# Attention with two experts stages on one core: one compact transpose of the local probabilities, spread by ScalarE; pooled probabilities normalised by GpSimd; key spans loaded whole with their zeros

**Profile.** How to read it: one execution, slowest core, us unless ns; L and a number is a source line. 1 busy time by engine, 2 the same in 40 slices (tenths; PEclk the granted TensorE clock), 3 DMA queues, 4 the chain that set the end, 5 groups by cost and what they waited for, 6 DMA issues and landing times.

```text
span 1091.2 us, 14966 instructions
## 1 busy us (share of the span) xinstructions
PE 1060.7 (97%) x6322; PEld 819.7 (75%) x6322; DVE 497.8 (46%) x860; ACT 336.9 (31%) x757; POOL 122.0 (11%) x91
## 2 busy tenths in 40 slices
PE   7899898999999999999999999999999999999998
PEld 4666543777788778877888788878887888788887
DVE  5999631854353335334533444344434443344331
ACT  5777422412232223222322232123212322232110
POOL 5665010100020002000200020002000200010000
PEclk8999998899999999999999999999999999999999
DMA  8777989400220022002100211020102020001111
GB/s 301 267 263 271 361 341 393 154 1 1 77 78 0 1 77 77 1 1 77 63 15 1 78 29 49 1 77 8 71 1 78 0 78 0 1 1 39 39 49 49
DMA packets 14674, 94.59 MB, mean 87 GB/s; under 512 B 2064, under 2 KB 2448, under 8 KB 10128
## 3 DMA queue, kind: packets, MB, share of 16 engines
q1 hardware_dynamic: 13744, 81.06, 19.8%
q10 hardware_dynamic: 864, 12.58, 3.0%
HBM read 88.92 MB, written 4.72 MB: 86 GB/s over the span
## 4 chain that ended last, share of the span: by engine, by line
PE 87%; DVE 7%; ACT 3%; DMA 2%; issue 1%; SPq 0%; ACTq 0%; DVEq 0%
PE banks L1300 25%; PE banks L1302 24%; PE banks L1301 24%; PE banks L1262 6%; DVE plT L747 2%; DMA ring4b<-in_wts 2%; PE banks L1244 1%; PE banks L1179 1%; ACT pd L550 1%; DVE xT L758 1%; PE banks L1199 1%; PE banks L1037 1%; DVE stat L721 1%; ACT pd L534 1%; DVE pl L714 1%
## 5 line engine op out<-in xcount | busy, mean ns | idle before, releaser
L1300 PE MATMUL banks<-w_hi,h_hi 128*128 128x512 f32 x1152 | 456.7, 396 | 0.0
L1302 PE MATMUL banks<-w_hi,h_lo 128*128 128x512 f32 x1152 | 452.0, 392 | 0.0
L1301 PE MATMUL banks<-w_lo,h_hi 128*128 128x512 f32 x1152 | 449.8, 390 | 0.0
L934 DVE SCALAR_TENSOR_TENSOR h_lo<-banks,h_hi 128x512 fp32r<-128x512 f32 (+1 forms) x320 | 203.7, 637 | 472.5 <-ACT h_hi L675 472.5
L675 ACT ACTIVATE h_hi<-banks 128x512 fp32r<-128x512 f32 (+1 forms) x320 | 177.6, 556 | 607.5 <-PE banks L1262 607.5
L1300 PEld LDWEIGHTS banks<-w_hi,h_hi 128*128 128x128 f32 x1152 | 216.7, 188 | 57.7 <-issue 11.7
L1302 PEld LDWEIGHTS banks<-w_hi,h_lo 128*128 128x128 f32 x1152 | 216.4, 188 | 51.3
L1301 PEld LDWEIGHTS banks<-w_lo,h_hi 128*128 128x128 f32 x1152 | 216.8, 188 | 46.8
L502 POOL TENSOR_TENSOR w_lo<-ring,w_hi 128x512 fp32r<-128x512 f32 x32 | 49.6, 1568 | 767.3 <-ACT w_hi L668 766.8
L1262 PE MATMUL banks<-cT,tst 128*128 128x512 f32 (+1 forms) x320 | 120.7, 379 | 0.9 <-DVE h_lo L934 0.9
L958 DVE SCALAR_TENSOR_TENSOR acc<-banks,prob,acc 128x512 f32<-128x512 f32 x126 | 93.5, 742 | 18.2 <-PE banks L1302 18.2
(11 more groups left out here) (151 smaller groups left out, 559.6 us busy)
## 6 DMA issues: line engine op xcount, KB each, us to landing
ring<-in_wts SPq DMA_DIRECT2D x16, 2048.0 KB, 8.1
ring4b<-in_wts SPq DMA_DIRECT2D x6, 2048.0 KB, 15.4
ring4a<-in_wts ACTq DMA_DIRECT2D x4, 2048.0 KB, 9.1
ring4a<-in_wts SPq DMA_DIRECT2D x4, 2048.0 KB, 11.9
vwin<-in_vwin SPq DMA_DIRECT2D x16, 384.0 KB, 6.1
in_b<-in_vq SPq DMA_DIRECT2D x8, 587.0 KB, 4.0
out<-acc SPq DMA_DIRECT2D x18, 256.0 KB, 2.0
ring<-in_wts ACTq DMA_DIRECT2D x2, 2048.0 KB, 11.3
```

Of the source, the lines that this page charges most:

```text
L934: e.scalar_tensor_tensor(out=h_lo[:, g % 2, f, 0:w], in0=z_bank(g, f)[:, 0:w], scalar=0.0, in1=h_hi[:, g % 2, f, 0:w], op0=ALU.max, op1=AL ...
L1300: e.matmul(b[:, :], h_hi[:, g % 2, f, tile], w2_hi[:, f, :], start=(f == 0), stop=False)
L1301: e.matmul(b[:, :], h_hi[:, g % 2, f, tile], w2_lo[:, f, :], start=False, stop=False)
L1302: got = e.matmul(b[:, :], h_lo[:, g % 2, f, tile], w2_hi[:, f, :], start=False, stop=(f == FT - 1))
```

**Old kernel.**

| what | value |
|---|---|
| time, median of 3 (lowest to highest) | 1093.18 us (1093.16 to 1093.72) |
| the profiled execution's own time | 1093.01 us |
| its span and mean granted TensorE clock | 1091.2 us, 0.991 |

**Computes.**

```python
q_d = q.reshape(B, H, Sd, 4, D).mean(axis=3)        # k_d, v_d alike; Sd = 144
out_d = sm_attn(q_d, k_d, v_d)                      # pooled softmax attention
out_up = np.repeat(out_d, 4, axis=2)
mask = np.abs(pos[:, None] - pos[None, :]) < 4      # local band
attn = softmax(np.where(mask, scale * q @ k.T, -1e9))
attn_out = out_up + attn @ v                        # (4, 8, 576, 64)
x = attn_out -> (2304, 512)
x = soft mixture of experts(x)      # 8 experts, 4 slots each; softmax over tokens and over slots
out = 8 dense experts(x), weighted by a balanced gate (8 row and column normalisations)
```

**Change tried.** VectorE transposes the local probabilities of a pair in one instruction, 128 partitions at a time, into a new tile `turn` with the same 12 blocks; ScalarE then copies each quad's 24 real columns of each block to its place in `plT` (`place`), behind the pooled exponentials of the next pair. ScalarE no longer normalises `pd`: GpSimd does, in one broadcast multiply behind the local one. The scale of the pooled maxima goes from VectorE to ScalarE. GpSimd pools the next pair ahead of the multiplies, instead of behind the local one. The pooled scores are four matmuls of 64 contraction rows and 144 columns, one bank for each head, instead of two of 128 rows and 288 columns: the key rows of a pair now lie head after head instead of interleaved. Every pair's spans come in one transfer of 1174 KB with the zeros beside the keys; before, from the fourth pair on, they came as one of 587 KB and two of 144 KB, over zeros that were already there.

```diff
+NTURN = 2
+    turn = sb(attn, "turn", [P, NTURN, 2 * NB, BK])
...
-            e.dma_start(spans[n][:, VALUE:QUERY + 1, :], vq_d[i, :, :, :]).then_inc(spans_in[n].sem, 16)
-            for hd in range(2):
-                e.dma_start(spans[n][hd::2, KEY + hd, EDGE:EDGE + S], k_d[i, hd, :, :]).then_inc(spans_in[n].sem, 16)
+            e.dma_start(spans[n], in_d[i, :, :, :]).then_inc(spans_in[n].sem, 16)
...
+        def normalise_pooled(i):        # GpSimd
+            n = i % NSM
+            e.tensor_tensor(pd[:, n, :, :], pd[:, n, :, :], pooled_stat[:, n, 2, :].unsqueeze(2).broadcast_to([SPH, 4, SP]),
+                            ALU.mult).then_inc(dprob.sem, 1)
         pool_spans(0)
         for r in range(PAIRS + 1):
+            if r + 1 < PAIRS:
+                pool_spans(r + 1)
             if r:
                 normalise_local(r - 1)
-            if r + 1 < PAIRS:
-                pool_spans(r + 1)
+                normalise_pooled(r - 1)
...
-        def normalise_pooled(i):        # ScalarE
-            n = i % NSM
-            on.wait_ge(soft, (i, "rec"))
-            for m in range(4):
-                got = e.activation(pd[:, n, m, :], pd[:, n, m, :], ACT.Copy,
-                                   scale=pooled_stat[:, n, 2, m:m + 1])
-            got.then_inc(dprob.sem, 1)
+        def place(i):                   # ScalarE
+            on.wait_ge(soft, (i, "turned"))
+            on.wait_ge(plT_zero, "zero")
+            if i >= NPT:
+                on.wait_ge(pv_done, i - NPT)
+            for j in range(QUADS):
+                kk = slice(BK * j, BK * (j + 1))
+                got = e.activation(plT[kk, i % NPT, :, j, 0:BQ], turn[kk, i % NTURN, :, 0:BQ], ACT.Copy)
+            got.then_inc(placed.sem, 1)
...
-            on.wait_ge(dmax, (i, "scaled"))
+            on.wait_ge(dmax, (i, "max"))
+            e.activation(pooled_stat[:, n, 0, :], pooled_stat[:, n, 0, :], ACT.Copy,
+                         scale=-SCALE / POOL ** 2).then_inc(dscaled.sem, 1)
...
             job((r, 0))
-            if 0 < r <= PAIRS:
-                normalise_pooled(r - 1)
             if r < PAIRS:
                 exp_local(r)
             job((r, 1))
             if r < PAIRS:
                 exps_pooled(r)
+            if 0 < r <= PAIRS:
+                place(r - 1)
...
-            for j in range(QUADS):      # VectorE, turn_local
-                kk = slice(BK * j, BK * (j + 1))
-                e.transpose(plT[kk, i % NPT, :, j, :], pl[kk, i % NPL, :, :]).then_inc(soft.sem, 1)
+            if i >= NTURN:
+                on.wait_ge(placed, i - NTURN)
+            e.transpose(turn[:, i % NTURN, :, :], pl[:, i % NPL, :, :]).then_inc(soft.sem, 1)
...
             for m in range(2):          # TensorE, pooled scores
-                got = e.matmul(bank[POOLED[m]][0:SPH, 0:2 * SP].rearrange("p (h k) -> p h k", h=2),
-                               pooled[:, i % NQP, QUERY, SPH * m:SPH * (m + 1)], pooled[:, i % NQP, KEY:KEY + 2, :],
-                               start=True, stop=True)
+                for hd in range(2):
+                    rr = slice(DH * hd, DH * (hd + 1))
+                    got = e.matmul(bank[POOLED[hd]][0:SPH, SP * m:SP * (m + 1)],
+                                   pooled[rr, i % NQP, QUERY, SPH * m:SPH * (m + 1)], pooled[rr, i % NQP, KEY + hd, :],
+                                   start=True, stop=True)
             got.then_inc(pscored.sem, 1)
```

More of the change, by code:

```diff
@@ L139, in dense_plan, with program @@
     return plan
-def program(nc, first_d, vq_d, k_d, vwin_d, wts_d, phi_d, gate_d, ident_d, sel_d, mask_d, out_d):
+def program(nc, in_d, vwin_d, wts_d, phi_d, gate_d, ident_d, sel_d, mask_d, out_d):
     F32, F32R, BF16 = mybir.dt.float32, mybir.dt.float32r, mybir.dt.bfloat16
@@ L253, in program @@
     mask_in = mark("mask", ["mask"], 16)
-    spans_in = [mark(f"spans{n}", [(n, "all")] + [(i, a) for i in range(n + NIN, PAIRS, NIN)
-                                                  for a in ("value_query", "key0", "key1")], 16) for n in range(NIN)]
+    spans_in = [mark(f"spans{n}", range(n, PAIRS, NIN), 16) for n in range(NIN)]
     vwin_in = [mark(f"vwin{n}", range(n, PAIRS, NVW), 16) for n in range(NVW)]
@@ L272, in program @@
     lmax = mark("local_max", [(i, n) for i in range(PAIRS) for n in ("max", "less")])
-    dmax = mark("pooled_max", [(i, n) for i in range(PAIRS) for n in ("max", "scaled")])
-    soft = mark("soft", [(i, n) for i in range(PAIRS) for n in ["sum", "eps", "rec"] + list(range(QUADS))])
+    dmax = mark("pooled_max", [(i, n) for i in range(PAIRS) for n in ("max",)])
+    soft = mark("soft", [(i, n) for i in range(PAIRS) for n in ("sum", "eps", "rec", "turned")])
     x_made = mark("x_made", [(i, jb) for i in range(PAIRS) for jb in range(2)])
@@ L286, in program @@
     pdT_copied = mark("pooled_copied", [(i, hd) for i in range(PAIRS) for hd in range(2)])
+    dscaled = mark("pooled_scaled", range(PAIRS))
+    placed = mark("placed", range(PAIRS))
     up_made = mark("up", range(PAIRS))
@@ L348, in unit1 @@
         return SOFT + 2 * e_
-    def spans_of(i):
-        return spans_in[i % NIN], (i, "all" if i < NIN else "key1")
     def loaded(u):
@@ L397, in load_spans @@
             n = i % NIN
[L398 to L402, removed]
-            e.dma_start(spans[n][:, VALUE:QUERY + 1, :], vq_d[i, :, :, :]).then_inc(spans_in[n].sem, 16)
-            for hd in range(2):
-                e.dma_start(spans[n][hd::2, KEY + hd, EDGE:EDGE + S], k_d[i, hd, :, :]).then_inc(spans_in[n].sem, 16)
+            if i >= NIN:
+                on.wait_ge(scored, i - NIN)
+                on.wait_ge(halved, i - NIN)
+            e.dma_start(spans[n], in_d[i, :, :, :]).then_inc(spans_in[n].sem, 16)
         def load_vwin(i):
@@ L433, in sync @@
                 on.wait_ge(v_turned, PAIRS - 1)
-                on.wait_ge(soft, (PAIRS - 1, QUADS - 1))
+                on.wait_ge(soft, (PAIRS - 1, "turned"))
                 on.wait_ge(turned, (PAIRS - 1, 1))
@@ L461, in pool_spans @@
             n = i % NIN
-            on.wait_ge(*spans_of(i))
+            on.wait_ge(spans_in[n], i)
             if i:
@@ L544, in exps_pooled @@
             on.wait_ge(stat_set, "set")
-            on.wait_ge(dmax, (i, "scaled"))
+            on.wait_ge(dmax, (i, "max"))
+            e.activation(pooled_stat[:, n, 0, :], pooled_stat[:, n, 0, :], ACT.Copy,
+                         scale=-SCALE / POOL ** 2).then_inc(dscaled.sem, 1)
             if i >= NSM:
                 on.wait_ge(turned, (i - NSM, 1))
+            on.wait_ge(dscaled, i)
             for hd in range(2):
@@ L550, in exps_pooled @@
                     got = e.activation(
-                        pd[:, n, 2 * hd + m, :], bank[POOLED[m]][0:SPH, SP * hd:SP * (hd + 1)], ACT.Exp,
+                        pd[:, n, 2 * hd + m, :], bank[POOLED[hd]][0:SPH, SP * m:SP * (m + 1)], ACT.Exp,
                         bias=pooled_stat[:, n, 0, 2 * hd + m:2 * hd + m + 1], scale=SCALE / POOL ** 2,
@@ L721, in max_pooled @@
             e.tensor_reduce(
-                pooled_stat[:, n, 0, :].rearrange("p (h m) -> p m h", h=2),
-                banks[0:SPH, POOLED[0]:POOLED[1] + 1, 0:2 * SP].rearrange("p m (h k) -> p m h k", h=2),
+                pooled_stat[:, n, 0, :].rearrange("p (h m) -> p h m", h=2),
+                banks[0:SPH, POOLED[0]:POOLED[1] + 1, 0:2 * SP].rearrange("p h (m k) -> p h m k", m=2),
                 AX.X, ALU.max).then_inc(dmax.sem, 1)
-            on.wait_ge(dmax, (i, "max"))
-            e.tensor_scalar(pooled_stat[:, n, 0, :], pooled_stat[:, n, 0, :], -SCALE / POOL ** 2, None,
-                            ALU.mult).then_inc(dmax.sem, 1)
         def sum_both(i):
@@ L741, in turn_local @@
             on.wait_ge(lprob, i)
-            if i >= NPT:
-                on.wait_ge(pv_done, i - NPT)
-            on.wait_ge(plT_zero, "zero")
-            for j in range(QUADS):
-                kk = slice(BK * j, BK * (j + 1))
-                e.transpose(plT[kk, i % NPT, :, j, :], pl[kk, i % NPL, :, :]).then_inc(soft.sem, 1)
+            if i >= NTURN:
+                on.wait_ge(placed, i - NTURN)
+            e.transpose(turn[:, i % NTURN, :, :], pl[:, i % NPL, :, :]).then_inc(soft.sem, 1)
         def combine(i):
@@ L1019, in scores @@
             at = spans[i % NIN]
-            on.wait_ge(*spans_of(i))
+            on.wait_ge(spans_in[i % NIN], i)
             on.wait_ge(mask_made, "mask")
@@ L1065, in values @@
             on.wait_ge(vwin_in[i % NVW], i)
-            on.wait_ge(soft, (i, QUADS - 1))
+            on.wait_ge(placed, i)
             if i:
@@ L1340 @@
     at = slice(EDGE, EDGE + S)
-    spans[:, :, VALUE, at] = heads_t(v)
-    keys = heads_t(k).reshape(PAIRS, 2, DH, S)
+    spans[:, :, VALUE, at], spans[:, :, QUERY, at] = heads_t(v), heads_t(q)
     for hd in range(2):
         rr = slice(DH * hd, DH * (hd + 1))
-        spans[:, hd::2, QUERY, at] = heads_t(q)[:, rr]
-        spans[:, hd::2, KEY + hd, at] = keys[:, hd]
```

(3 more changed lines are left out.)

**Outcome.** Change in run time: +0.72%.

| | median us | lowest to highest | runs |
|---|---|---|---|
| before | 1093.2 | 1093.16 to 1093.72 | 4 |
| changed | 1101.13 | 1099.94 to 1103.07 | 4 |

The changed kernel is slower: ratio 1.0072, 95% interval 1.006 to 1.0084. The profiled execution took 1103.07 us, the longest of the four, with a span of 1101.3 us (before 1091.2) and a mean granted clock of 0.983 (before 0.991).

The account below looks back on a forecast made before the run. VectorE's chain was taken to hold most attention rounds, with TensorE and ScalarE taking over after the change. 15 rounds at 0.9 us gave 13.5 us, less 0.5 for late loads: 1093.2 - 13 = 1080.2 us, range 1071 to 1090.

Parts of the forecast that it names:

- a gain of 0.9 us in each of 15 rounds: Attention rounds of 7.2 us: TensorE (6.7 us busy) and ScalarE (5.7) take over from VectorE; 13.5 us gained in all.
- ScalarE's new work: Attention rounds: four copies and a scale run behind the pooled exponentials while TensorE makes the next scores, off its path.
- the overlap of the pooled scores: Pooled scores on TensorE, 4 * 0.415 us at most: the two heads' halves, on other array rows, may overlap.
- VectorE's chain: Attention rounds: it holds most of them, VectorE busy 23.5 of 25 us; VectorE alone could give 2 us a round.
- ScalarE's exchange: ScalarE in attention rounds: four multiplies of 0.4 us go, four copies and a scale come, about 0.3 us more.
- One transpose of 128 partitions: VectorE in attention rounds: expected at the 568 ns of 32 partitions; three of four go, saving 1.7 us a round.
- GpSimd's multiply of 576 columns: GpSimd in attention rounds: adds 1.25 us, from 4.1 to 5.3 us, still under a round.
- a shift of the attention's end: Experts behind attention: their weight transfers move forward with its end, so the gain reaches the kernel's end, less 0.5 us.
- The way to a slower kernel that was named: Span and weight loads: 4 MB of zeros, 9 us of transfers, and earlier span needs stall rounds; about 1097 us, slower 0.08.

**Why the prediction was wrong.**

The prediction said 1080 us, 1071 to 1090, by a gain of 0.9 us in each of 15 rounds; measured were 1101.13 us, 7.9 us slower than before.

**The main cause.** The four copies with which ScalarE places the transposed probabilities take 1.78 us a round, and they stand in its order ahead of work for which TensorE waits. In the rounds that end a batch this work is the copy of the partial logits, a job of the first expert stage. With only their place in that order changed, behind this copy, the kernel took 1092.2 instead of 1101.1 us: 9.0 us, more than the whole loss. With the placement given back to VectorE and all else of the change kept it took 1088.0 us. In the three rounds that end a batch, the copy of the second partial logits starts behind the 1.8 us of copies; TensorE idled 2.16 us for it, against 0.56 to 0.81 before, and these rounds cost 5.2 us more than before. Behind two of the three waits TensorE's clock was down (0.65 of full from 82 to 88 us, 0.50 from 118 to 124 us, where it had been 1.00 in both), and the three rounds there cost 4.6 us more. These two sums are of the profiled executions, which differ by 10.1 us; the medians differ by 7.9. With 16 filling matmuls, which change no value, in each of these waits the clock stayed up in one case and fell less in the other, and the kernel took 1097.9 us, 3.2 us less. So about 3 of the 7.9 us go by way of the clock.

**The step that failed.** The prediction held that ScalarE's new work stands behind the pooled exponentials, beside TensorE's next scores, and so on no path; a round would then be as long as TensorE's and ScalarE's busy time, 0.9 us shorter. The copies were looked at only against what stood before them, the pooled exponentials, and rightly found to run beside TensorE's pooled scores. What stands behind them in ScalarE's order wasn't followed: the small copy of the pooled output (`up`), for which VectorE's sum of both outputs (`xT`) waits, for which TensorE's transposes wait, and behind them ScalarE's copies `x` again, a ring of 6.7 us in a quiet round where 6.4 us were before; and in a batch-end round the partial logits. A sum of busy times (TensorE 23.4, ScalarE 20.0 of 25 us) can't show that, since a ring's length is that of its waits. The 0.9 us didn't come out of the busy times either: 7.2 us less TensorE's 6.7 is 0.5 us, and the overlap of the pooled scores, which would have to give the rest, was left without a number (it gave 0.45 us a round). Nor did VectorE's chain hold the rounds everywhere: it held most of the seven from 56 to 106 us, while the 6.4 us of the first quiet rounds were already a ring of ScalarE and TensorE.

The danger could have been seen in the order of ScalarE's instructions in the diff and in the trace before: there the copy of the second partial logits started at the end of the last pooled exponential (81.47 us), and TensorE already waited 0.56 us for it.

**Mis-sized.** ScalarE's exchange, four multiplies for four copies and a small scale, was put at +0.3 us a round. The multiplies took 1.32 us, the copies take 1.78 us and the scale 0.19 us: +0.65 us. A copy moves 288 columns where a multiply had 144, and it took 439 against 402 ns, although only 32 partitions take part where a multiply had 72. The Trainium skill, ScalarE: Activation LUTs, "What ACT_TABLE_LOAD costs", gives 186 ns + 0.833 ns a column for an activation with immediate scale and bias on 128 partitions, which makes an estimate of 426 ns for 288 columns; the trace agrees within 13 ns on 32 partitions.

**What held.** One transpose of 128 partitions took 564 ns, as one of 32 had (568 ns), so VectorE was relieved: busy for 15.6 instead of 23.5 us of the 25 from 65 to 90 us. GpSimd's multiply of 576 columns took 1.14 us (1.25 counted), and GpSimd didn't become the bound. The pooled scores fell from 1.16 to 0.71 us a round. Together with the rest of the change these are worth something: without the copies on ScalarE, with the four transposes back on VectorE, the kernel was 5.2 us faster than before, at 5.9 us a quiet round. How much each gives wasn't measured. And a shift of the attention's end did reach the end of the kernel: 9.9 us there, 10.1 us in the span.

**The way to a slower kernel that was named.** The kernel did get slower, but for another reason. The prediction's way there was that the zeros, now loaded with every pair's spans, and GpSimd's need of the spans a round earlier would stall rounds. With the loads of before, and all else of the change kept, the kernel took 1098.6 us, 2.5 us less than the changed one, with intervals that overlap, and its batch-end rounds stayed at 9.2 us. In the two profiled executions the difference lay in the three rounds in which the changed kernel ran at the lower clock (6.7, 6.8 and 7.0 us instead of 9.0, 8.4 and 9.2). So at most a third of the loss is the loads', by where the clock falls; why they shift that stays open.

**What stays open.** The quiet rounds' ring. A rule made from the chain, that moving the copies out of it by one step in ScalarE's order would bring 5.9 to 6.2 us a round, was wrong: the kernel took 1107.6 us. ScalarE then also waited out TensorE's 1.2 us of pooled scores and transposes (7.0 us a quiet round), and in two rounds, of 11.2 and 10.9 us, TensorE stood idle 1.96 us for the copies and ran at the lower clock behind. With three of the four copies left out, the kernel took 1085.5 us; its quiet rounds, 5.2 to 6.5 us, are then close to GpSimd's 5.2 us of work and to TensorE's chain, and which of the two holds them isn't shown.

**What to carry to other kernels.**

When work moves to an engine with time to spare, write down that engine's order in a round and ask of each instruction behind the new work who waits for it; do it for the rounds with extra jobs as well as for the plain ones. Busy shares tell how short a round could get, but the ring through the queues tells how long it is, and a step taken out of one ring can close another, so put new work where the engine would wait anyway. A wait of 2 us on TensorE costs more than itself when the clock falls behind it, as it did behind two of three here.

**What the runs showed of the hardware.**

VectorE's transpose of 384 columns took as long on 32 partitions (568 ns) as on 128 (564 ns). Two halves of 64 contraction rows into two banks, 8 matmul records of 144 columns, took 0.71 us where 4 records of 128 rows and 288 columns took 1.16 us, although they hold the same number of columns. The same instructions at TensorE's lower level took 1.51 instead of 0.88 us (48 small matmuls of 32 by 64) and 1.17 instead of 0.69 us; the level changed at different rounds in kernels that differ only in a load or in 48 filling matmuls. After three idle stretches of 2.16 us in one execution the level was the lower one twice, and once it stayed up.
